# Keys and queries side by side in one load, and scores by row and column tiles of the array

## The edit

On the host the arrays of keys and queries, each 576 numbers to a row, are joined along the last axis. A step's keys and queries then come in one load with rows of 4608 bytes in place of three loads with rows of 2304 bytes. The zeros, the four memsets that write them and the waits on those are gone. The score matmuls take 64 rows of the array, those of their head, for both operands, in place of 128.

```diff
-        k_t = at("k_t", 0, [P, PAIRS, S])
-        q_pad = at("q_pad", 24576, [P, PAIRS, 2, S])
+        k_q = at("k_q", 0, [P, PAIRS, 2, S])
...
-                sp.dma_start(k_t[:, c, :],
-                             kT[bass.ds(b, 1), c, :, :].rearrange("a p n -> (a p) n")).then_inc(qk_loaded[c], 16)
-                for j in range(2):
-                    sp.dma_start(q_pad[head_rows(j), c, j, :],
-                                 qT[bass.ds(b, 1), c, head_rows(j), :].rearrange("a p n -> (a p) n")
-                                 ).then_inc(qk_loaded[c], 16)
+                sp.dma_start(k_q[:, c, :, :].rearrange("p a n -> p (a n)"),
+                             kqT[bass.ds(b, 1), c, :, :].rearrange("a p n -> (a p) n")).then_inc(qk_loaded[c], 16)
...
-                    if t == 1:
-                        pe.wait_ge(pads_ready, 2)
-                    elif t == 2:
+                    if t == 2:
                         pe.wait_ge(masks_ready, 2)
-                    pe.wait_ge(qk_loaded[c], 48 * b + 48)
+                    pe.wait_ge(qk_loaded[c], 16 * b + 16)
...
                         done = nc.tensor.matmul(at[head_rows(j), i * KW:(i + 1) * KW],
-                                                q_pad[:, c, j, i * QT:(i + 1) * QT],
-                                                k_t[:, c, key_start(i):key_start(i) + KW],
+                                                k_q[head_rows(j), c, 1, i * QT:(i + 1) * QT],
+                                                k_q[head_rows(j), c, 0, key_start(i):key_start(i) + KW],
                                                 start=False, stop=(i == last - 1))
...
-            pe.wait_ge(consts_ready, 4)
+            pe.wait_ge(consts_ready, 2)
...
-            act.wait_ge(consts_ready, 4)
+            act.wait_ge(consts_ready, 2)
...
-            for j in range(2):
-                nc.vector.memset(q_pad[head_rows(1 - j), 0, j, :], 0.0).then_inc(consts_ready, 1)
             for constant, value in ((eps_rms, 1e-6), (mean_w, 1.0 / D)):
                 nc.vector.memset(constant[:], value).then_inc(consts_ready, 1)
-
-            for j in range(2):
-                nc.vector.memset(q_pad[head_rows(1 - j), 1:, j, :], 0.0).then_inc(pads_ready, 1)
...
-        "qT": turned(q), "kT": turned(k), "v_win": v_win,
+        "kqT": np.concatenate([turned(k), turned(q)], axis=3), "v_win": v_win,
```

More of the change, by code:

```diff
@@ L88, in key_start, with build @@
     return 0 if tile == 0 else tile * QT - WINDOW
-def build(nc, qT, kT, v_win, w_gate1, w_val1, w_out1, rms_g, w_gate2, w1, w2, out):
+def build(nc, kqT, v_win, w_gate1, w_val1, w_out1, rms_g, w_gate2, w1, w2, out):
     with ExitStack() as ctx:
@@ L164, in build @@
         consts_ready = sem("consts_ready")
-        pads_ready = sem("pads_ready")
         small_loaded = sem("small_loaded")
```

## What the kernel has to compute

```python
# attention: B, H, S, D = 4, 8, 576, 64; window 32, dilation 4
scores = scale * np.matmul(q, k.transpose(0, 1, 3, 2))
rel = pos[:, None] - pos[None, :]
mask_plain = (rel >= 0) & (rel < window)
mask_dil = (rel >= 0) & (rel < window * dilation) & (rel % dilation == 0)
scores = np.where(masks[None, :, :, :], scores, -1000000000.0)
scores = scores - np.max(scores, axis=-1, keepdims=True)
attn = np.exp(scores)
attn = attn / (np.sum(attn, axis=-1, keepdims=True) + 1e-09)
x = np.matmul(attn, v)                 # -> 2304 tokens x 512
# gated layer: 512 -> 1536 -> 512
xn = x / rms * rms_g
x = silu(xn @ w_gate) * (xn @ w_val) @ w_out
# experts: 8 of 512 -> 1024 -> 512, weighed by a Sinkhorn-normalised P
for e in range(E):
    out += P[:, e:e + 1] * (np.maximum(x @ w1[e], 0.0) @ w2[e])
```

## The kernel as it stood

| what | value |
|---|---|
| median of 3 runs | 2063.74 us |
| the profiled execution: its time, its span | 2062.44 us, 2060.6 us |
| PE (TensorE matmul) busy | 2022.6 us, 98% |
| DVE (VectorE) busy | 1357.0 us, 66% |
| ACT (ScalarE) busy | 798.3 us, 39% |
| POOL (GpSimd) busy | 620.4 us, 30% |
| DMA, mean over the span | 57 GB/s, 117.66 MB |

### One profiled run, no edit

One profiled execution on the slowest core, in us unless ns is written; L12 is line 12 of the kernel. 1 busy time (PEld: TensorE's weight loads), 2 busy tenths in 40 slices (PEclk: granted clock), 3 DMA queues, 4 the chain that ended last, 5 costly groups with the idle time before them and its releaser, 6 DMA issues.

```text
span 2060.6 us, 31129 instructions
## 1 busy us (share of the span) xinstructions
PE 2022.6 (98%) x11382; PEld 1853.7 (90%) x11382; DVE 1357.0 (66%) x2082; ACT 798.3 (39%) x1558; POOL 620.4 (30%) x598
## 2 busy tenths in 40 slices
PE   8899999999999999999999999999999999999999
PEld 6689999999999899899899899999988998998997
DVE  6877877777757655555555555554557777777776
ACT  5654545555533233233323323323333343343342
POOL 5754445354311211211211211212214333333331
PEclk9999999999999999999999999999999999999999
DMA  9601212222110110110110110110112211211211
GB/s 226 160 22 62 81 61 65 72 62 63 41 42 21 42 42 20 41 41 20 41 41 20 41 40 21 41 36 25 42 41 103 82 61 61 81 62 61 77 66 62
DMA packets 85577, 117.66 MB, mean 57 GB/s; under 512 B 5121, under 2 KB 56833, under 8 KB 85505
## 3 DMA queue, kind: packets, MB, share of 16 engines
q1 hardware_dynamic: 85504, 116.69, 18.1%
HBM read 111.95 MB, written 4.72 MB: 57 GB/s over the span
## 4 chain that ended last, share of the span: by engine, by line
PE 92%; DVE 4%; issue 2%; POOL 1%; ACT 0%; DMA 0%; SPq 0%; DVEq 0%; POOLq 0%; ACTq 0%
PE ps L809 15%; PE ps L811 15%; PE ps L810 15%; PE ps L800 15%; PE ps L799 15%; PE ps L798 15%; PE ps L698 1%; PE ps L715 1%; DVE act_lo L1469 1%; PE ps L730 1%; DVE x L1408 0%; DMA q_pad<-qT 0%; POOL expo L498 0%; DVE row_max L1326 0%; DVE acc L1585 0%
## 5 line engine op out<-in xcount | busy, mean ns | idle before, releaser
L809 PE MATMUL ps<-x,w_hi 128*128 128x384 f32 x1848 | 625.7, 339 | 11.0 <-DVE y_c L1442 3.0
L811 PE MATMUL ps<-x,w_lo 128*128 128x384 f32 x1848 | 622.6, 337 | 0.0
L810 PE MATMUL ps<-x,w_hi 128*128 128x384 f32 x1848 | 621.7, 336 | 0.0
L1585 DVE SCALAR_TENSOR_TENSOR acc<-ps,prob,acc 128x512 f32<-128x512 f32 x528 | 383.1, 747 | 168.9 <-PE ps L800 168.9
L798 PE MATMUL ps<-w_hi,h_hi 128*128 128x512 f32 x1152 | 449.7, 390 | 4.2 <-DVE acc L1585 4.2
L800 PE MATMUL ps<-w_hi,h_lo 128*128 128x512 f32 x1152 | 450.6, 391 | 0.0
L799 PE MATMUL ps<-w_lo,h_hi 128*128 128x512 f32 x1152 | 450.3, 391 | 0.0
L809 PEld LDWEIGHTS ps<-x,w_hi 128*128 128x128 f32 x1848 | 349.5, 189 | 22.9 <-issue 6.2
L1442 DVE TENSOR_TENSOR y_c<-ps,y_c 128x384 f32<-128x384 f32 x132 | 73.5, 557 | 440.9 <-PE ps L811 440.9
L1079 ACT ACTIVATE ps<-ps 128x384 f32<-128x384 f32 x132 | 62.7, 475 | 753.8 <-PE ps L811 753.6
L810 PEld LDWEIGHTS ps<-x,w_hi 128*128 128x128 f32 x1848 | 349.5, 189 | 2.5
(11 more groups left out here) (147 smaller groups left out, 2308.0 us busy)
## 6 DMA issues: line engine op xcount, KB each, us to landing
w_raw<-w SPq DMA_DIRECT2D x128, 512.0 KB, 4.3
w_raw<-w_gate SPq DMA_DIRECT2D x18, 512.0 KB, 5.2
val_raw<-w_val SPq DMA_DIRECT2D x18, 512.0 KB, 3.6
w_raw<-w_out SPq DMA_DIRECT2D x18, 512.0 KB, 3.9
v_t<-v_win SPq DMA_DIRECT2D x16, 432.0 KB, 7.1
k_t<-kT SPq DMA_DIRECT2D x16, 288.0 KB, 7.6
q_pad<-qT SPq DMA_DIRECT2D x32, 144.0 KB, 8.1
result<-acc SPq DMA_DIRECT2D x5, 768.0 KB, 3.9
```

Of the source, the lines that this page charges most:

```text
L809: nc.tensor.matmul(dst, hi, x_hi, start=(opens and c == 0), stop=False, skip_group_check=True)
L810: nc.tensor.matmul(dst, hi, x_lo, start=False, stop=False, skip_group_check=True)
L811: last = nc.tensor.matmul(dst, lo, x_hi, start=False, stop=(c == HALF_D - 1), skip_group_check=True)
L1585: nc.vector.scalar_tensor_tensor(out=o, in0=y, scalar=weight, in1=o, op0=ALU.mult, op1=ALU.add).then_inc(o_free, 1)
```

## Measured

The edit hardly moved the run time (-0.25%).

The changed kernel takes 2057.01 us (median of 22 runs, 2053.57 to 2060.21) against 2062.56 us for the kernel before (22 runs, 2056.92 to 2067.08). The ratio is 0.9975, with a 95% interval of 0.9968 to 0.9981: faster by about 5 us, a quarter of a per cent.

What follows compares the result with a forecast made beforehand. Only some 100 us of attention could change, bounded by full DMA engines until about 60 us, then VectorE; 2 us from the start plus 1 to 2 us from later loads and waits: 2063.7 - 3.7 = 2060 us, range 2051 to 2066 us.

Steps and rivals of the forecast that it cites:

- The frame: Whole kernel: the change acts only on the sixteen attention steps, some 100 us of 2064; TensorE's matmuls in other layers stay.
- its first term: Start of the chain of attention steps, while DMA engines are full: 2 us won by faster loads.
- If the longer rows move some 15% faster, the start of the chain is 2 us earlier: Fourth step's query load and loads queued before: longer rows some 15% faster, 7.62 us less about 1 us, start 2 us earlier.
- The start of the chain 2 us earlier: Fourth step's scores, at 16.84 us before: the chain starting there was to begin 2 us earlier.
- 1 to 2 us from later loads and waits: Attention steps after the chain's start: a further gain of 1 to 2 us; direct score waits on loads were 2.5 us.
- From 60 us on VectorE is the limit, and an earlier start is kept: Attention from 60 us, VectorE 9.83 and 9.79 of 10 us busy: earlier loads buy nothing themselves, an earlier start is kept.
- The memsets give about nothing: Before the loads land, VectorE is 5.67 of 10 us busy and has room: dropping the memsets gives about nothing.
- half the rows of the array do not shorten the stream: Score matmuls, 20 rows in 0.98 us: already quick, so using half the array's rows should not shorten them.
- The way to the slower side: Score matmuls: 64-row tiles of two heads no longer overlap, 1.8 us more a step, 14 us showing, 2078 us; slower 0.04.

## Afterwards

### Why the prediction was right, and where its reasons were wrong

The time was forecast at 2060 us, no change beyond half a per cent, in a range of 2051 to 2066 us; it is 2057.01 us, ratio 0.9975. The forecast of 2060 us stood for a gain of 3.7 us from a median of 2063.7 us; against the median of 22 runs before, 2062.56 us, the gain is 5.5 us. The frame held: only some 100 us of attention can change. The path to the number was partly wrong, and that the sum came so near was partly luck: its first term had the wrong cause, and the largest piece of the gain in the profiles was not in it.

**Main cause.** The kernel is faster because the queries no longer arrive in loads over 64 partitions. With two loads a step over 64 partitions each, rows of 4608 bytes, the kernel took 1.0013 of the time before (2062.84 us); with two loads over 128 partitions each, rows of 2304 bytes, it took 0.9985 (2057.14 us); with one load over 128 partitions, rows of 2304 bytes, 0.9976 (2055.58 us), as the whole change with its 0.9975. With the three old loads and the rest of the change it took 1.000. So the length of the rows brought nothing, with wide loads or with narrow ones. In the first 20 us the DMA engines are busy 91% to 92% of the time in the kernels before, after and with either pair of loads, but move 4.1 MB where loads over 64 partitions are among them and 4.9 to 5.2 MB where not: a byte of a narrow load takes more of the engines' time. The Trainium skill, page "SBUF — State Buffer", section "Door 1: The DMA port swizzle", says that the rate depends on how many of 16 ports the partitions reach, and that 64 adjacent partitions reach only half of them. The runs agree in direction: the four kernels with loads over 64 partitions moved 171 to 195 GB/s in the first 10 us and 221 to 241 in the next, the four without moved 224 to 233 and 266 to 293. No run shows the ports themselves.

**"If the longer rows move some 15% faster, the start of the chain is 2 us earlier": failed as a reason.** The sum asked for the right effect of a wrong cause: between 10 and 20 us the rate rose by a third, from 221 to 293 GB/s, but not by the length of the rows. Rows of 2304 bytes in one wide load moved 282 GB/s between 10 and 20 us, against 221 before; rows of 4608 bytes in narrow loads moved 239. The Trainium skill, page "DMA: Bandwidth & Descriptors", section "Specifications", puts the least size for full rate at 512 bytes, which both lengths exceed; the runs agree, as the length made no difference. The trace before held a hint, though a weak one: from issue to landing the narrow loads of 144 KB took 8.1 us (median), the wide ones of 288 KB 7.6 us. The narrow ones stand in the queue behind the wide one, so these times alone do not show that width costs anything.

**"The start of the chain 2 us earlier": the size held.** The fourth step's scores start at 15.12 us in place of 16.84, which is 1.7 us. In the profiles of the other kernels with loads over 64 partitions they start at 16.2 to 16.6 us, and in all four with wide loads at 15.1 to 15.2 us, so that 1.1 to 1.7 us is what can be said.

**"1 to 2 us from later loads and waits": this term was mis-sized and mis-placed.** Between the profiles before and after, another 3.8 us are won from the fourth step to the last. All of it arises in the sixth step: before, TensorE stood still there for 2.48 us, with no semaphore to wait for, and then ran for 4 us at a granted clock of 0.57; from this step to the next it took 8.94 us before and 4.85 us after. The trace before lists such waits as "issue", 6.4 us in five of them before 300 us at the matmuls that weigh the values; they were left out of the sum, which counted only waits on loads by name. How firm the 4 us are is said under what stays open.

**"From 60 us on VectorE is the limit, and an earlier start is kept": held in what it was used for, not in its reach.** VectorE is busy 9.83 of 10 us between 60 and 70 us before and after. But before, the chain that ended last, followed from 58 us on, runs through VectorE up to 74 us, then through GpSimd to 82 us and through TensorE to 92 us, and VectorE is busy 7.45 of 10 us between 80 and 90 us. The start is kept all the same: the lead of 5.5 us at the last step's scores shows in the end, with a span 6.3 us shorter.

**"The memsets give about nothing", "half the rows of the array do not shorten the stream": held.** With the memsets kept and 128-row matmuls, but the new load, the ratio was 0.9976; with the tiles and without memsets, but the old loads, 1.000. Twenty rows of score matmuls take 0.97 us by 64-row tiles and took 0.98 us. The way to the slower side, that the tiles of the two heads no longer overlap, did not come about. The Trainium skill, page "TensorEngine Tiling (Array Packing)", section "Gotcha 1: PSUM Pressure", says that different row tiles cannot access one PSUM bank at the same time, which would have been such a way; here the row tiles of both heads write one bank, and the trace shows no cost. Whether two row tiles ever wrote at the same time no run shows.

**What stays open.** Why TensorE pauses in the sixth step with narrow loads and not with one wide one; with two wide loads it paused for 1.31 us. The pause follows a late fetch of instructions in time (last section), but taking 0.8 MB of value loads out of the kernel before, from 20 us on, left the pause at 2.46 us, while the kernel gained 0.17%. So the split of the gain, 1.7 us by an earlier start and about 4 us by the pause and its clock, is read from one profile of each kernel, and single profiles differ by such amounts. With the old loads and the new tiles the profile was 6 us shorter than the one before, 2.4 us of it by the last step's scores, and the ratio was 1.000. With one wide load of short rows the lead at the last step's scores was 3.4 us in place of 5.5, after a longer pause in the ninth step (2.57 us), at the same ratio. Whether one wide load is better than two is open too.

### What to carry to other kernels

Where DMA engines are full, look at how many partitions each load covers before the length of its rows: a load of half the partitions can cost engine time that no byte count shows, and laying keys and queries out so that each of their loads covers all 128 took what was moved in the first 20 us from 4.1 to 5.2 MB here. Count pauses marked "issue" on the engine that sets the end as a cost that a change may move, though what they wait for is not shown here. And where a change has three parts, the unlikely one may carry it all; the two parts on TensorE and VectorE together changed nothing that could be measured (ratio 1.000).

### What the runs showed of the hardware that was not expected

A pause of TensorE in the middle of like matmuls, with nothing that the profile shows to wait for, goes with a fetch of instructions about 3 us earlier. In the DMA view of single microseconds a fetch of 16 KB stands ahead of the sixth step's pause; kernel before, 28 to 29 us:

```profile
q8 instruction: 1, 0.02, 8.8%
```

and kernel after, 22 to 23 us, with none in this queue from then to 31 us:

```profile
q8 instruction: 1, 0.02, 7.3%
```

In five kernels with the pause it ends 3.0 to 3.4 us after the start of the microsecond in which that fetch appears: 28 and 31.18 us before, 27 and 30.00 with the old loads and the new tiles, 28 and 31.27 with two loads over 64 partitions each, 27 and 30.19 in the kernel before with two value loads cut short, 25 and 28.37 with two loads over 128 partitions each. In the three with one load, the fetch is at 22 or 23 us, and TensorE comes to that place at about 27 us without a stop. The ninth step has such a pause in all eight kernels (0.99 to 3.48 us), and it ends 3.0 to 3.5 us after a fetch in each: 47 and 50.14 us before, 41 and 44.26 after. Not every fetch has a pause behind it; that at 36 us in the kernel before has none. The Trainium skill, page "Runtime: NRT & Kernel Launch", section "Instruction fetch mechanics", says that instructions are refilled in blocks of 16 KiB by DMA at a mostly hidden cost. The size agrees (46 packets, 0.75 MB in a run). If the pauses are waits for these fetches, the cost is not hidden in this kernel: one pause is 3.48 us, with two loads over 64 partitions each. Neither that TensorE waits for the fetch nor that data in the engines make it late is shown; the times only fit.

After pauses of like length in the sixth step the granted clock of the next 4 us fell to 0.57 in the kernel before (2.48 us) and to 0.61 with two loads over 64 partitions each (2.19 us), and stayed at 1.00 in the kernel before with two value loads cut short (2.46 us) and with the old loads and the new tiles (1.96 us); the rows do not tell why.
